# Clustered attention with two MLPs: the row maxima one place ahead, their turn moved before the P·V products, row sums in another bank

### What does this kernel compute?

```python
def _attn_ref(q, k, v, centroids):        # B, H, S, D = 2, 8, 768, 64; 16 clusters
    q_n = q / (norm(q) + 1e-06); k_n = k / (norm(k) + 1e-06); c_n = centroids / (norm(centroids) + 1e-06)
    q_assign = argmax(einsum('bhsd,hcd->bhsc', q_n, c_n), -1)
    k_assign = argmax(einsum('bhsd,hcd->bhsc', k_n, c_n), -1)
    mask = q_assign[:, :, :, None] == k_assign[:, :, None, :]
    scores = np.where(mask, scale * (q @ k.T), -1e9)
    attn = exp(scores - max(scores)); attn = attn / (sum(attn) + 1e-09)
    return attn @ v

def _moe_ref(x, w_in, w_out, a, b):       # x 1536x512, w_in 512x2048
    h = x @ w_in
    g = (a[0] + a[1]*h + a[2]*h**2 + a[3]*h**3) / (1 + |b[0]|*|h| + |b[1]|*h**2 + 1e-6)
    return g @ w_out

def _moe2_ref(x, w1, w2, w3, w_out):      # d_ff 1024
    return ((x @ w1) * (x @ w2) @ w3) @ w_out
```

### What was edited?

Products for the row maxima run one place further ahead (LEAD 0 to 1), so that the first for unit u+2 stands inside step u, behind the last scores. The transpose of the maxima (turn_maxima) and the cluster similarities move ahead of the sums and of the six P·V products. The row sums of units 0 to 12 lie in bank 0 and not in bank 7, where the clusters are worked out. The merge of the two halves' maxima is a reduction and a multiply-and-minimum in place of one operation on two operands, and the sign of row 96 changes with it. The SyncE queue waits for the turned maxima early in the step, issues the copies of the rests ahead of the output copies, loads the early weights in halves, and copies 17 mask rows in place of 32. ScalarE, VectorE and GpSimd have their operations in another order. The last two units are reordered too (left out here).

```diff
-            MROW = ph("MROW", [P, 2, NT], F32)
-            ph("GAP_G", [P, 38 + NT - 2 * NT], F32)
+            MROW = ph("MROW", [P, NT, 2], F32)
+            MROW_BOTH = ph("MROW_BOTH", [P, NT], F32)
+            ph("GAP_G", [P, 38 + NT - 3 * NT], F32)
...
-        LEAD = 0
+        LEAD = 1
         TAIL_UNITS = UNITS - 2
+        LATE_SUMS = UNITS - 3
...
+        def sums_bank(u):
+
+            return psum[:, 7 if u >= LATE_SUMS else 0, 0:QS]
...
+        def load_early(sp, u):
+            f = (u - 1) // 2
+            if u % 2 == 1:
+                sp.dma_start(WRAW[f][:, IL, :].rearrange("p (k n) -> p k n", k=KT),
+                             w_in[:, f * P:(f + 1) * P].rearrange("(k p) n -> p k n", p=P)).then_inc(ld_w[f], 16)
+            else:
+                sp.dma_start(WRAW[f][:, OL, :], w_out[f * P:(f + 1) * P, :]).then_inc(ld_wo[f], 16)
...
             def place_masks(u):
 
+                if u < 4:
+                    sp.wait_ge(ops_const, 2 * u + 2)
                 sp.wait_ge(masks_copied, u + 1)
                 for side, which in ((0, BQ), (1, BK)):
                     for x in range(2):
                         part = (2 * side + x) * QUAD
-                        sp.dma_start(operand(u % 4, which)[D:D + QUAD, x * HALF:(x + 1) * HALF].bitcast(F32),
-                                     MROWS[part:part + QUAD, :].bitcast(F32)).then_inc(mask_rows, 16)
+                        sp.dma_start(operand(u % 4, which)[D:D + CONST + 1, x * HALF:(x + 1) * HALF].bitcast(F32),
+                                     MROWS[part:part + CONST + 1, :].bitcast(F32)).then_inc(mask_rows, 16)
...
             copy_rows(0)
+            load_v(0)
+            load_qk(4)
+            sp.dma_start(COEF[:, 0:4], a.rearrange("(o n) -> o n", o=1).partition_broadcast(P)).then_inc(ld_coef, 16)
             copy_rows(1)
-            load_v(0)
-            sp.dma_start(COEF[:, 0:4], a.rearrange("(o n) -> o n", o=1).partition_broadcast(P)).then_inc(ld_coef, 16)
             sp.dma_start(COEF[:, 4:6], b.rearrange("(o n) -> o n", o=1).partition_broadcast(P)).then_inc(ld_coef, 16)
             copy_rows(2)
+            load_v(1)
             copy_rows(3)
-            load_qk(4)
             place_maxima(0)
-            load_weights(sp, 0, ld_w[0])
-            load_v(1)
+            load_early(sp, 1)
+            load_early(sp, 2)
             place_masks(2)
-
-            place_maxima(1)
+            load_early(sp, 3)
 
             def step(u):
                 if has(u + 5):
                     load_qk(u + 5)
-                load_v(u + 2)
-                if (u + 1) % 2 == 1 and u + 1 < 2 * EARLY_W - 2:
-                    load_weights(sp, (u + 2) // 2, ld_w[(u + 2) // 2])
+                place_maxima(u + 1)
+                if u + 4 <= 2 * EARLY_W:
+                    load_early(sp, u + 4)
                 if has(u + 4):
                     copy_rows(u + 4)
-                if 1 <= u <= 12:
-                    place_x(u - 1)
-                if has(u + 4):
                     copy_rests(u + 4)
                 if has(u + 3):
                     place_masks(u + 3)
-                if u <= 12:
-                    place_maxima(u + 2)
+                load_v(u + 2)
+                if has(u - 2):
+                    place_x(u - 2)
...
+                    if u < TAIL_UNITS and n == 1 and x == 0 and has(u - 2):
+                        pe.wait_ge(x_made, u - 1)
...
             def sums(u):
 
-                if has(u - 1):
+                if u < LATE_SUMS:
+                    pe.wait_ge(sm_free, maxima_read(u + 1, 5) - 1)
+                else:
                     pe.wait_ge(x_made, u)
-                if has(u + 3):
-                    pe.wait_ge(masks_copied, u + 4)
+                    pe.wait_ge(masks_copied, UNITS)
                 pe.wait_ge(p_added, (NT - 1) * (u + 1))
                 for g in range(4):
-                    last = mm(SUMS[g * QUAD:(g + 1) * QUAD], ONES, PSUMS[:, u % 2, g * QS:(g + 1) * QS], True, True)
+                    last = mm(sums_bank(u)[g * QUAD:(g + 1) * QUAD], ONES, PSUMS[:, u % 2, g * QS:(g + 1) * QS], True, True)
                 last.then_inc(sums_done, 1)
...
             turn_maxima(0)
+            score_max(1, 0)
             keep_busy(6, 6)
-
-            score_max(1, 0)
 
             def step(u):
                 scores(u, 0)
+                score_max(u + 1, 1)
                 scores(u, 1)
-                score_max(u + 1, 1)
+                score_max(u + 1, 2)
                 scores(u, 2)
-                score_max(u + 1, 2)
+                score_max(u + 1, 3)
                 scores(u, 3)
-                score_max(u + 1, 3)
+                score_max(u + 1, 4)
                 scores(u, 4)
-                score_max(u + 1, 4)
+                score_max(u + 1, 5)
                 scores(u, 5)
-                score_max(u + 1, 5)
+                score_max(u + 2, 0)
                 if has(u + 4):
                     sides(u + 4)
+                turn_maxima(u + 1)
+                if has(u + 3):
+                    similarities(u + 3)
                 if has(u - 1):
                     sums(u - 1)
                 probs_v(u, 0)
                 probs_v(u, 1)
-                turn_maxima(u + 1)
                 probs_v(u, 2)
-                if has(u + 3):
-                    similarities(u + 3)
                 probs_v(u, 3)
                 probs_v(u, 4)
                 probs_v(u, 5)
-                if u <= 12:
-                    score_max(u + 2, 0)
...
             def step(u):
                 exponent(u, 0)
-                exponent(u, 1)
                 if u >= 1:
                     scale_masks(u + 2)
+                exponent(u, 1)
                 exponent(u, 2)
                 exponent(u, 3)
                 exponent(u, 4)
+                exponent(u, 5)
                 if has(u - 1):
                     take_out(u - 1)
-                exponent(u, 5)
+                if has(u - 2):
+                    round_x(u - 2)
+                copy_maxima(u + 1)
                 if has(u + 4):
                     round_q(u + 4)
                 if has(u - 1):
                     reciprocal_sums(u - 1)
-                copy_maxima(u + 1)
                 if has(u + 4):
                     round_k(u + 4)
                 if 1 <= u + 1 <= 2 * EARLY_W:
                     split_early_hi(act, u + 1)
-                if has(u - 1):
-                    round_x(u - 1)
...
                 dve.wait_ge(sims_ready, u + 1)
-                if has(u - 4):
-                    dve.wait_ge(x_made, u - 3)
                 if has(u - 1):
                     dve.wait_ge(masks_copied, u)
...
             def row_max(u, n):
                 for x in range(2):
                     dve.wait_ge(sm_ready, 2 * (NT * u + n) + x + 1)
-                    nc.vector.tensor_reduce(MROW[:, x, n:n + 1], maxima_bank(u, n, x), AX.X, ALU.max).then_inc(sm_free, 1)
+                    nc.vector.tensor_reduce(MROW[:, n, x:x + 1], maxima_bank(u, n, x), AX.X, ALU.max).then_inc(sm_free, 1)
...
                 dve.wait_ge(sm_free, 2 * NT * (u + 1))
                 if has(u - 1):
                     dve.wait_ge(nm_turned, u)
-                nc.vector.scalar_tensor_tensor(NM[:, u // 2 % 2, u // 2 % 2], MROW[:, 0], -CAP, MROW[:, 1],
-                                               ALU.max, ALU.max).then_inc(nm_ready, 1)
+                nc.vector.tensor_reduce(MROW_BOTH, MROW, AX.X, ALU.max).then_inc(merged, 1)
+                dve.wait_ge(merged, u + 1)
+                nc.vector.tensor_scalar(NM[:, u // 2 % 2, u // 2 % 2], MROW_BOTH, -1.0, CAP, ALU.mult, ALU.min).then_inc(nm_ready, 1)
...
+            row_max(1, 0)
 
             def step(u):
-                row_max(u + 1, 0)
-                if u >= 1:
-                    turn_one_hot(u + 2)
                 row_max(u + 1, 1)
                 row_max(u + 1, 2)
                 row_max(u + 1, 3)
                 row_max(u + 1, 4)
                 row_max(u + 1, 5)
                 merge_maxima(u + 1)
+                row_max(u + 2, 0)
+                if has(u + 3):
+                    turn_similarities(u + 3)
                 if has(u + 4):
                     rests(u + 4)
+                if has(u + 3):
+                    clusters_largest(u + 3)
+                    clusters_second(u + 3)
                 if has(u - 1):
                     divide_first(u - 1)
+                if has(u + 3):
+                    write_one_hot(u + 3)
+                if has(u - 1):
                     divide_last(u - 1)
                 if has(u + 3):
-                    turn_similarities(u + 3)
-                    clusters_largest(u + 3)
-                    clusters_second(u + 3)
-                    write_one_hot(u + 3)
+                    turn_one_hot(u + 3)
...
             for slot in range(4):
                 if slot > 0:
                     pool.wait_ge(ops_const, 2 * slot)
```

(152 more changed lines are left out.)

3 lines of the change are left out of this document (removed).

### What did one profiled run look like?

One profiled execution on the slowest core, in us unless ns is written; L12 is line 12 of the kernel. 1 busy time (PEld: TensorE's weight loads), 2 busy tenths in 40 slices (PEclk: granted clock), 3 DMA queues, 4 the chain that ended last, 5 costly groups with the idle time before them and its releaser, 6 DMA issues.

```text
span 723.7 us, 13415 instructions
## 1 busy us (share of the span) xinstructions
PE 708.5 (98%) x5027; PEld 604.8 (84%) x5027; DVE 551.5 (76%) x967; ACT 440.6 (61%) x866; POOL 352.5 (49%) x263
## 2 busy tenths in 40 slices
PE   8799999999999999999999999999999999999998
PEld 7577778778776788888888888888889999998898
DVE  6989889889975577768766786898996464677982
ACT  5377776777765878878667677775543323224542
POOL 5078787887875646752222222541004666462022
PEclk9999999999999999999999999999999999999999
DMA  7345766766520452000000014531011111000111
GB/s 165 93 121 148 185 168 161 190 151 174 133 69 12 121 160 78 1 1 0 1 1 0 1 26 91 144 89 55 4 30 30 31 30 43 16 1 16 45 59 59
DMA packets 71425, 52.53 MB, mean 73 GB/s; under 512 B 30336, under 2 KB 63296, under 8 KB 71360
## 3 DMA queue, kind: packets, MB, share of 16 engines
q1 hardware_dynamic: 70576, 51.47, 27.5%
q10 hardware_dynamic: 784, 0.20, 0.1%
HBM read 28.35 MB, written 3.15 MB: 44 GB/s over the span
## 4 chain that ended last, share of the span: by engine, by line
PE 88%; SPq 3%; DMA 3%; DVE 3%; POOL 1%; issue 1%; ACT 1%; POOLq 0%; DVEq 0%; ACTq 0%
PE psum L1525 86%; DMA OPS<-XT 3%; SPq L1465 1%; POOL PSUMS L2204 1%; DVE MROW L2058 1%; PE psum L1530 1%; DVE OPS L1997 1%; PE psum L1610 0%; SPq L1433 0%; SPq L1440 0%; SPq L1432 0%; DMA BQS<-NMT 0%; SPq L380 0%; SPq L378 0%; ACT P L1839 0%
## 5 line engine op out<-in xcount | busy, mean ns | idle before, releaser
L611 POOL TENSOR_TENSOR G<-TT,G 128x512 fp32r<-128x512 f32 x47 | 61.2, 1302 | 149.8 <-ACT G L479 149.8
L2058 DVE TENSOR_REDUCE MROW<-psum 128x1 f32<-128x384 f32 x192 | 97.7, 551 | 10.6 <-PE psum L1525 7.3
L1525 PE MATMUL psum<-XT,WSPLIT 128*128 128x512 f32 x360 | 86.5, 389 | 0.0
L1525 PE MATMUL psum<-G,WSPLIT 128*128 128x512 f32 x360 | 86.2, 389 | 0.0
L1839 ACT ACTIVATE P<-psum 128x384 f32<-128x384 f32 x136 | 58.5, 503 | 42.3 <-PE psum L1525 40.5
L529 DVE SCALAR_TENSOR_TENSOR HH<-UU,ABSB,psum 128x512 f32<-128x512 f32 x48 | 35.9, 747 | 62.4 <-ACT TT L457 62.4
L1525 PEld LDWEIGHTS psum<-XT,WSPLIT 128*128 128x128 f32 x360 | 67.6, 188 | 14.0
L1525 PEld LDWEIGHTS psum<-G,WSPLIT 128*128 128x128 f32 x360 | 67.6, 188 | 14.0
L1525 PE MATMUL psum<-XT,SW 128*128 128x384 f32 x384 | 71.7, 334 | 0.0
L454 ACT ACTIVATE UU<-psum,ABSB 128x512 f32<-128x512 f32 x48 | 33.1, 689 | 59.7 <-PE psum L1525 59.7
L1525 PEld LDWEIGHTS psum<-XT,SW 128*128 128x128 f32 x384 | 67.1, 188 | 0.1
(11 more groups left out here) (184 smaller groups left out, 1607.3 us busy)
## 6 DMA issues: line engine op xcount, KB each, us to landing
XT<-XS SPq DMA_DIRECT2D x64, 96.0 KB, 2.9
OPS<-XT SPq DMA_DIRECT2D x24, 192.0 KB, 3.0
W3R<-in_moe_w SPq DMA_DIRECT2D x32, 128.0 KB, 2.9
RAWF<-in_moe_w SPq DMA_DIRECT2D x16, 256.0 KB, 3.1
RAWQK<-in_q SPq DMA_DIRECT2D x16, 192.0 KB, 3.0
BQS<-OPS SPq DMA_DIRECT2D x16, 192.0 KB, 3.9
OPS<-OPS SPq DMA_DIRECT2D x16, 192.0 KB, 4.2
V<-in_v SPq DMA_DIRECT2D x16, 192.0 KB, 2.8
```

Of the source, the lines that this page charges most:

```text
L611: nc.gpsimd.tensor_tensor(G[:, n % 2, 1, :], TT[:, n % 4, :], G[:, n % 2, 0, :].bitcast(F32), ALU.subtract).then_inc(g_lo, 1)
L1525: return nc.tensor.matmul(o, stationary, moving, start=start, stop=stop, skip_group_check=True)
L2058: nc.vector.tensor_reduce(MROW[:, x, n:n + 1], maxima_bank(u, n, x), AX.X, ALU.max).then_inc(sm_free, 1)
```

### How long did it take before?

| | |
|---|---|
| time, median of 3 | 725.14 us (724.26 to 727.68) |
| the profiled execution's own time | 725.51 us |
| its span | 723.7 us |
| TensorE busy | 708.5 us, 98% |
| VectorE, ScalarE, GpSimd busy | 551.5, 440.6, 352.5 us |
| TensorE granted clock | 1.0 throughout |
| the chain that ended last | TensorE 88%, SyncE queue 3%, DMA 3%, VectorE 3% |

### What was expected?

The prediction took TensorE, busy in 98% of the span, to set the end: 725.1 - 4.5 (queue's order) + 0.4 (merge and start) = 721.0 us, range 717.5 to 730.

### What happened to the run time?

Run time went up by 7.3%.

| | before | after |
|---|---|---|
| median | 725.64 us (724.26 to 727.68) | 778.55 us (778.10 to 779.13) |
| ratio, 95% interval | | 1.0728 [1.0704, 1.0752] |
| span of the profiled execution | 723.7 us | 777.2 us |
| TensorE busy | 708.5 us, 98% | 724.2 us, 93% |
| TensorE's mean granted clock | 1.0 | 0.969 |

The change makes the kernel 7.3% slower, far outside the forecast range of 717.5 to 730 us.

The account below looks back on a forecast made before the run.

Parts of the forecast that it names:

- contrary case: First maxima product waits for mask rows, or GpSimd holds the merge: 0.8 us in 14 steps, 731.5 us; slower: 0.26.
- The 4.5 us to be won from the queue's order: Eight steps, copies of the rests issued ahead of the output copies: excess over unhindered steps gone, 4.5 us won.
- The 0.4 us for the merge and the start: Turn right behind the sides, pair of merge operations ready nearly in time, transpose moved at the start: 0.4 us added.

### Why was the prediction wrong?

**The main cause.** The kernel went from 725.6 to 778.6 us because each DMA of mask rows was cut from 32 to 17 rows. With 17 rows one of the 16 DMA engines serves a copy (a DMA share of 0.07 at 20 GB/s while four were in flight), so the four copies of a unit, 102 KB, take by estimate about 5 us. TensorE wants them 6 us into each step, and waited 3.0 us in 14 steps, 41.8 us in all. With 32 rows again and all else as changed the kernel took 724.2 us, as long as before the change (ratio 1.0011 [0.9993, 1.0030]). With 19 rows it took 787.1, with 16, 18 and 24 rows 723.9, 725.0 and 726.6.

**The step that failed.** The prediction counted 17 rows for 32 as a gain in bytes, and its sum of 721.0 us put the wait of the first maxima product for the mask rows at nothing. For its contrary case it took the time to landing, 2.5 us, from the profile's row of the 32-row copy and put the rows at 7 us into the step, about 1 us late. It thus named the right wait at the right product, but with a price from a copy of another shape: 0.8 us in place of 3.0. This case gave 731.5 us, above the top of the stated range of 730, and missed the measured time by 47 us. In truth 32 rows have hardly any such wait (two of 14, 1.6 us in all, at 724.2 us), and 17 have a far longer one. Size predicts nothing here, since 25.5 KB took longer than 48 KB.

**What nothing in the sum stood for: the clock.** Behind each 3 us of idle time the granted clock fell (0.63 from 125.5 to 128.0 us, part of it at 1.2 GHz), and sides, similarities and sums took 1.26, 1.51 and 0.87 us in place of 0.82, 0.85 and 0.51. With filler products in the idle time, and the rows as late as before, the kernel took 758.5 us: of the 54.4 us that 17 rows cost against 32, 18 to 20 are the clock (the times and the ratios differ by 2 us, as the kernels ran on different chips) and about 34 the waiting.

**The 4.5 us to be won from the queue's order: right, within the interval.** In the kernel before, with nothing changed but the copies of the rests ahead of the output copies, steps fell from 13.3 to 12.77 us and the time to 720.8 us beside 723.8, ratio 0.9950 [0.9933, 0.9967]. That is 3.6 us by the ratio, 2.4 to 4.9 by its interval, so the 4.5 is not refuted. With 32 rows the change has it too: its chain no longer passes through the copies of the rests.

**The 0.4 us for the merge and the start: too small, and the reason matters.** The prediction took it that the pair, a short reduction and a second operation, is ready nearly in time; that GpSimd could hold the second it named only in its contrary case. The reduction takes 0.17 us, but the second (one operand and two constants) took 0.87 us on average, as long as the two-operand form that it replaces (0.93 us in the same place), since it ends when a GpSimd addition ends: with GpSimd idle the same operation took 0.17 us. With 32 rows the turn, moved to right behind the sides, waits about 0.3 us for it in seven steps and longer in three. With 32 rows and one reduction for the whole merge the kernel took 718.9 us, ratio 0.9911, against 724.2 us and 1.0011 with the change's merge: the merge costs 5 to 7 us, and eats all that the queue's order gave. TensorE's waits for the merge are 4.8 us of that (7.4 us in ten waits against 2.6 in one); the rest was not traced.

**The counted gain was there.** 725.6 less the 4.5 to be won is about the 721 us forecast, and with 16 rows and one reduction the changed order gives 718.1 us, ratio 0.9926 [0.9912, 0.9939]. The forecast was of a change whose two small parts, the number of rows and the form of a six-element operation, were taken as neutral.

### What carries over to other kernels?

A DMA's cost follows its shape before its bytes: choose the number of rows so that it has a large divisor up to 16 (16, 18, 24 and 32 rows were equal here to within 0.4%, 17 and 19 cost 7 to 9%), and never carry a landing time over from a copy of another shape; a DMA share of 0.06 to 0.07 in a profile is one engine working alone. Price a new wait of some microseconds on TensorE with the clock that falls behind it, here 18 to 20 us on top of 34. And when an operation is moved onto the path, ask whether its form can be held by a neighbour: its mean time in the old place says so already (0.8 us for six elements).

### What did the hardware show that was not expected?

- A wait for a slow DMA can stand in the profile as "issue": the 25.5 KB copies have no landing time in the list of DMA issues, so the 41.8 us of waits for them name no DMA. The DMA share (0.06 to 0.07) and the order of work gave it away. The missing landing time alone did not: the copies of 18 and 24 rows have none either, and their waits are 0.2 to 0.7 us.
- Filler products into unused columns of a bank, 2.6 us of them in a wait of 3, made a slow kernel 18 to 20 us faster without anything arriving sooner.
- The queue's order is on a knife's edge. With the maxima's copy ahead of the q and k loads and the output copies behind it, 32 rows took 748.0 us in place of 724.2: the copies ahead filled all 16 engines (share 1.0 from 90 to 93 us) and the product that needs the mask rows started 3.9 us after their last issue.
